# The low parts of a tile's transposed probabilities: one VectorE instruction over two PSUM banks in place of one per bank

**Profiler page.** The page is one execution under the profiler, slowest core; times in us unless marked ns, Lnnn a source line. Parts: engine busy times, 40 slices in busy tenths (PEclk is TensorE's granted clock), DMA queues, the critical chain, the costliest instruction groups (busy, mean ns, idle before and its releaser), DMA issues. The chain is left out here.

```text
span 1321.6 us, 19756 instructions
## 1 busy us (share of the span) xinstructions
PE 1181.9 (89%) x6228; PEld 1039.9 (79%) x6229; DVE 529.8 (40%) x1111; ACT 414.9 (31%) x848; POOL 599.8 (45%) x297
## 2 busy tenths in 40 slices
PE   5999999997899999999999999950599999999991
PEld 4888888886799999999999999840488888888871
DVE  6999999993322222222222222254011111111112
ACT  3888888882111111111111111030122322322222
POOL 4344555445322222222222200055899696996823
PEclk9999999997899999999999999985699999999996
DMA  4444444451111000010010000033354333442335
GB/s 115 119 101 114 122 122 121 104 162 65 64 32 33 32 32 33 32 32 32 32 34 0 0 1 0 0 128 135 112 175 139 131 145 133 138 172 103 125 114 198
DMA packets 56295, 115.07 MB, mean 87 GB/s; under 512 B 6848, under 2 KB 22976, under 8 KB 56256
## 3 DMA queue, kind: packets, MB, share of 16 engines
q1 hardware_dynamic: 40768, 65.27, 16.8%
q0 software_dynamic: 11456, 41.95, 9.2%
q10 hardware_dynamic: 4032, 7.34, 1.5%
HBM read 73.77 MB, written 27.00 MB: 76 GB/s over the span
## 5 line engine op out<-in xcount | busy, mean ns | idle before, releaser
L858 ACT ACTIVATE m_hh<-m_psH 128x384 fp32r<-128x384 f32 x128 | 63.0, 492 | 468.0 <-PE m_psH L819 468.0
L884 DVE SCALAR_TENSOR_TENSOR m_hl<-m_psH,m_hh 128x384 fp32r<-128x384 f32 x128 | 71.3, 558 | 206.6 <-ACT m_hh L858 206.6
L896 DVE SCALAR_TENSOR_TENSOR acc<-m_psY,gates,acc 128x512 f32<-128x512 f32 x84 | 63.1, 751 | 165.4 <-PE m_psY L834 165.4
L49 POOL TENSOR_TENSOR m_w1h<-m_w1raw,one 128x2048 fp32r<-128x2048 f32 x8 | 28.8, 3603 | 203.6 <-PE m_psH L819 203.6
L819 PE MATMUL m_psH<-xh,m_w1h 128*128 128x384 f32 x512 | 111.9, 341 | 10.4 <-DVE m_hl L884 5.9
L819 PE MATMUL m_psH<-xh,m_w1l 128*128 128x384 f32 x512 | 110.9, 339 | 0.0
L819 PE MATMUL m_psH<-xl,m_w1h 128*128 128x384 f32 x512 | 110.8, 339 | 0.0
L834 PE MATMUL m_psY<-m_w2l,m_hh 128*128 128x512 f32 x384 | 105.2, 395 | 0.0
L834 PE MATMUL m_psY<-m_w2h,m_hl 128*128 128x512 f32 x384 | 105.2, 395 | 0.0
L834 PE MATMUL m_psY<-m_w2h,m_hh 128*128 128x512 f32 x384 | 105.1, 395 | 0.0
L819 PEld LDWEIGHTS m_psH<-xh,m_w1h 128*128 128x128 f32 x512 | 92.9, 192 | 13.7 <-DVE m_hl L884 6.2
(11 more groups left out here) (229 smaller groups left out, 2353.8 us busy)
## 6 DMA issues: line engine op xcount, KB each, us to landing
m_raw<-in_moe_w POOLq DMA_DIRECT2D x28, 1024.0 KB, 5.5
sorted_x<-xl SPq DMA_DIRECT2D x8, 1024.0 KB, 5.7
m_w1raw<-in_moe_w SPq DMA_DIRECT2D x8, 1024.0 KB, 4.9
m_space<-in_moe_w SPq DMA_DIRECT2D x8, 1024.0 KB, 5.5
sl_xrow<-sorted_x SPq DMA_DIRECT2D x29, 256.0 KB, 2.7
sorted_y<-sl_y ACTq DMA_DIRECT2D x28, 256.0 KB, 2.0
k<-kN SPq DMA_DIRECT2D x32, 192.0 KB
m_raw<-in_moe_w SPq DMA_DIRECT2D x4, 1024.0 KB, 5.4
```

What stands on the lines that cost most here:

```text
L49: return pool.tensor_tensor(dst, src, ones_like(one, src), ALU.mult)
L858: act.activation(hh[g % 2][:, fc, :], psH[fc % 2][:, 0:HALF], ACT.Relu).then_inc(h_hi, 1)
L884: dve.scalar_tensor_tensor(hl[g % 2][:, fc, :], psH[fc % 2][:, 0:HALF], 0.0, f(hh[g % 2][:, fc, :]), ALU.max, ALU.subtract).then_inc(h_lo, 1)
L896: dve.scalar_tensor_tensor(acc[:, T, :], psY[t][:], gates[:, bass.ds(T * E + e, 1)], acc[:, T, :], ALU.mult, ALU.add).then_inc(y_used, 1)
```

**Starting point.**

| what | value |
|---|---|
| median of 3 runs | 1318.86 us (1317.77 to 1320.75) |
| the profiled execution's own time | 1323.16 us |
| its span | 1321.6 us |
| busy over the span: PE, DVE, ACT, POOL | 89%, 40%, 31%, 45% |
| low parts (L638, DVE) | 192 instructions, 97.2 us, mean 548 ns |
| row maxima (L627, DVE) | 96 instructions, 91.3 us, mean 951 ns |
| exponentials (L530, ACT) | 96 instructions, 95.4 us, mean 994 ns |
| high parts (L522, ACT) | 192 instructions, 84.1 us, mean 493 ns |

**Computes.**

```python
mask = q_bucket[:, :, :, None] == k_bucket[:, :, None, :]
scores = scale * np.matmul(q, k.transpose(0, 1, 3, 2))
scores = np.where(mask, scores, -1000000000.0)
scores = scores - np.max(scores, axis=-1, keepdims=True)
attn = np.exp(scores)
attn = attn / (np.sum(attn, axis=-1, keepdims=True) + 1e-09)
return np.matmul(attn, v).astype(np.float32)
# then x = _moe_ref(x, ...) and _moe2_ref(x, ...)
```

**Change tried.** The two banks of `psT` become one tensor of two banks. VectorE waits for both high parts of a tile and makes the low part of all six blocks in one instruction of 128x768. The semaphore `pt_lo` counts one per tile in place of two, and TensorE waits for it once, ahead of a tile's six transposes, in place of once ahead of each three. `high` stays one instruction per bank.

```diff
-        psT = [ps(f"psT{j}", [P, 512]) for j in range(2)]
+        psT = ps("psT", [P, 2, 512])
...
                 pe.wait_ge(probs_ready, n + 1)
+                if not isinstance(n, int) or n >= 1:
+                    pe.wait_ge(pt_lo, n)
                 for b in range(2):
-                    if not isinstance(n, int) or n >= 1:
-                        pe.wait_ge(pt_lo, n * 2 + (b - 1))
                     for c in range(HT):
                         chunk = b * HT + c
-                        mm = pe.transpose(psT[b][:, c * P:(c + 1) * P],
+                        mm = pe.transpose(psT[:, b, c * P:(c + 1) * P],
                                           probs[i % 2][:, chunk * P:(chunk + 1) * P], ident[:])
...
                 if third == 0:
-                    pe.wait_ge(pt_lo, m * 6 + 6)
+                    pe.wait_ge(pt_lo, m * 3 + 3)
...
-                               psT[b][:, 0:HALF].rearrange("p (c q) -> p c q", c=HT),
+                               psT[:, b, 0:HALF].rearrange("p (c q) -> p c q", c=HT),
...
-            def low(n, b, par, i):
-                dve.wait_ge(pt_hi, n * 2 + (b + 1))
-                at = (slice(None), par, slice(b * HT, (b + 1) * HT), slice((i % HT) * P, (i % HT + 1) * P))
-                dve.tensor_tensor(ptl[at], psT[b][:, 0:HALF].rearrange("p (c q) -> p c q", c=HT),
-                                  f(pth[at]), ALU.subtract).then_inc(pt_lo, 1)
+            def low(n, par, i):
+                dve.wait_ge(pt_hi, n * 2 + 2)
+                at = (slice(None), par, slice(None), slice((i % HT) * P, (i % HT + 1) * P))
+                dve.tensor_tensor(ptl[at].rearrange("p (b c) q -> p b c q", b=2),
+                                  psT[:, :, 0:HALF].rearrange("p b (c q) -> p b c q", c=HT),
+                                  f(pth[at]).rearrange("p (b c) q -> p b c q", b=2), ALU.subtract).then_inc(pt_lo, 1)
...
-                    for b in range(2):
-                        low(n, b, s // 3 % 2, i)
+                    low(n, s // 3 % 2, i)
```

More of the change, by code:

```diff
@@ L213, in norm_index @@
             return pr * MISC_PER_PAIR + (MISC[STEPS + s - 2, 0][0] - MISC_PER_PAIR)
-        first_banks = psO, psT[0], psT[1], psS[1][:, 0, :]
+        first_banks = psO, psT[:, 0, :], psT[:, 1, :], psS[1][:, 0, :]
         block = ctx.enter_context(nc.Block())
```

**Effect.** The edit cost 0.84% of the run time.

The changed kernel takes 1331.0 us (median of 4 runs, 1327.47 to 1332.03) against 1318.67 us (4 runs, 1317.77 to 1320.75) for the kernel before. The ratio is 1.0084, 95% interval 1.0066 to 1.0103, so slower by 0.8% and clear of the noise. The profiled execution after took 1327.47 us, its span is 1325.9 us; that of before took 1323.16 us.

What follows compares the result with a forecast made beforehand. The prediction took VectorE and TensorE as both almost never idle over most of attention. A 12 us loss from waits, less 6 us saved by the merged instruction, made 6 us slower: 1325 us, range 1311 to 1342 us.

Steps and rivals of the forecast that it cites:

- a loop that was pipelined by halves and becomes serial: Attention's loop of low part, transposes, high part, low part loses its overlap by halves; slower was given chance 0.53.
- The term for the waits: Attention: VectorE waits for both high parts, TensorE for the whole low part; about 0.13 us lost per tile, 12 us.
- about half of the tiles meet a wait: Attention: about half of the tiles meet one of the two new waits; elsewhere another engine is late anyhow.
- The term for the saving: Attention's low part: one instruction of 0.95 us replaces a pair spanning 1.01 us; 0.06 us per tile, 6 us.
- The other side: Attention: phases shift, both new waits vanish behind VectorE's queue, full 6 us saved, 1313 us; faster was given 0.30.

**Why the prediction was right: a pipeline by halves was made serial.**

**Main cause.** The merged low part waits for both high parts of a tile, and the next tile's transposes wait for the whole low part. In the kernel before, the transposes began before the low part was finished in 42 of 82 tiles, and the low part before the second high part was finished in 55 of 82; in the changed kernel neither happens. Put into the kernel before without the merged instruction, these two waits stretched the time from the first to the last row maximum of attention from 272.1 to 282.7 us; the changed kernel stands at 279.7 us. (All three were measured with one wait more, which keeps GpSimd still behind attention while VectorE makes the gates of the first mixture.) So the waits cost 10.6 us and the merged instruction gives 3.0 us back, a loss of 7.6 us in the stretch and about 9 us in the whole time (1314.36 to 1323.43 us). These stretches are one trace each, and a second trace of the changed kernel, on the chip where the two waits were tried together, has 280.9 us. The cost of the waits is far beyond such a difference of 1.2 us; of what the merged instruction gives back, 1.8 to 3.0 us, the size is uncertain, and the times alone do not show it (their intervals overlap).

**The direction and its mechanism.** The prediction forecast 1325 us, slower, from a loop that was pipelined by halves and becomes serial. The runs bear this out: each wait alone cost 3 to 5 us (medians of 1319.37 us with TensorE's wait and 1318.48 us with VectorE's, from 1314.36 us; 4.6 and 2.9 us by the ratios). In a round of the trace after, low part, transposes, high parts and low part follow each other with gaps of at most 0.15 us, 2.77 us a round. The loop is not serial throughout: high parts still begin before the transposes end, in 60 of 79 tiles. By the stretch of the row maxima the waits cost more together than singly, 10.6 us against 3.8 and 3.0 us. The timelines fit: with TensorE's wait alone the low part still begins early in 54 of 81 tiles, with VectorE's alone the transposes in 54 of 80, with both neither does.

**The term for the waits.** The prediction put them at 0.13 us a tile, 12 us; they measured 10.6 us in the stretch, or 0.11 us a tile, and 12.0 us by the ratios of the whole times (1.0052 over 0.9961). Its condition, that about half of the tiles meet a wait, came out (42 and 55 of 82). The 0.13 us itself was assumed and not added up from rows, so that it lies so near is in part luck.

**The term for the saving.** The prediction took the merged instruction at 0.95 us, 0.06 us less than the pair, 6 us over 96 tiles. The instruction measured 0.956 us, right to 0.01 us, but only 3.0 us came back, or 1.8 us by the second trace. The step that was too large was to count the saving in every tile: the prediction itself says that it holds if VectorE alone sets the pace, and then took all of it. That TensorE and ScalarE take the other part is argued from their waits, and was not tried by itself. The reduction from which the price was taken reads the two banks of the scores, not, as the prediction says, the same two banks; the price held all the same. (And 96 tiles in 300 us would be 3.1 us each; the stretch measured 272.2 us for 95, the 2.9 us that the prediction names. Nothing hangs on it.) For one instruction alone, the Trainium skill's page "VectorE: DVE Perf Modes" (section "The TRN2 errata") has 120 cycles and one per element for a read from PSUM; by it an estimate for 384 elements is 525 ns and for 768 elements 925 ns, a saving of 125 ns for the pair. The trace has 548 and 956 ns, but the pair spans only 1.01 us, since its instructions overlap in the records, so 0.05 us is what was there to save.

**The size of the whole.** 6 us were forecast and the medians differ by 12.3 us (ratio 1.0084), so the forecast was half of it. About 9 us are the change's own. The rest was not in the prediction: behind attention, VectorE's two small gate instructions can fall beside GpSimd's instructions that split weights into a high and a low part, and then last as long as those. In the profile before this befell two of them (4.53 and 3.30 us), in the profile after one (4.38 us), so the profiled executions differ by 4.3 us only. With the overlap taken away the kernel before took 1314.36 us in place of 1319.14 us. That the changed kernel loses more to it in its usual runs than the kernel before would account for the remaining 2.5 to 3 us, but no run shows it.

**The other side.** That both new waits would vanish behind VectorE's own queue, 1313 us, did not come: VectorE's idle time ahead of low parts and row maxima rose from 5.2 to 17.6 us in the 240 us from 40 to 280 us.

**What to carry to other kernels.**

Where two halves of a tile go around a loop through several engines, a merged instruction saves a little (0.05 us a pair here) but makes its producer finish both halves and its consumer wait for both; look in the timeline for the consumer that starts between the two old instructions, and price that overlap first. In the kernel before, TensorE began to load for the next transposes at 160.05 us while the second low part ran until 160.46 us. When two engines are both some 94% busy over a stage, as VectorE and TensorE here (75.65 and 75.49 of 80 us), do not count on the whole of what one of them saves: here 1.8 to 3.0 us of some 5 us came back, by single traces. And when the stage changes by another amount than the whole, look at what follows for instructions whose length depends on what runs beside them, and quiet them in both kernels before comparing.

**What the runs showed of the hardware.**

A VectorE instruction on 128x12 values took 4.53 us beside a GpSimd instruction of 4.58 us and ended 0.04 us after it (333.28 against 333.24 us); with GpSimd still it took 0.17 us. The next one but one, on 128x48, took 3.30 us beside GpSimd's next instruction of 3.60 us, and 0.21 us without. The reciprocal between them, 0.23 us, was not held, and neither was the reduction ahead of them, which took 0.19 us in the kernel after while GpSimd's split ran. The Trainium skill's page "SBUF — State Buffer" (section "SBUF: two separate sides") says that VectorE and GpSimd share a pair of ports by an exclusive lock: a VectorE instruction with two inputs in SBUF, or in a mode that uses two ports, and a GpSimd instruction that reads SBUF shut each other out, and the one that starts first keeps the pair for its whole length. The trace agrees by these numbers: both times GpSimd's instruction had started first (328.66 against 328.75 us, 333.20 against 333.57 us), and the second of the held ones reads two tensors. The trace does not show the mode of the first. It also shows in attention: the first instruction on the row sums, 128x3, took 3.69 us in the last pair of heads, where GpSimd split weights for 4.50 us, and 0.21 us where GpSimd was still.

One VectorE instruction over both PSUM banks of the transposed probabilities took 956 ns, the row maximum over the two banks of the scores 951 ns, each over 768 elements.
